# Gated linear attention and two feed-forward stages on one core: engine loops written out as straight programs with constant waits

## The chip, the cores and the metric

The kernel runs on one NeuronCore of one Trainium2 chip. Its engines are TensorE (PE: matmuls, weight loads and transposes, results in PSUM banks), VectorE (DVE), ScalarE (ACT), GpSimd (POOL) and SyncE (SP, which issues all DMAs here). Each runs its own program and they meet only at semaphores. The metric is the device time of one execution in microseconds (us), lower is better; the kernel before takes 1050.79 us, the median of three runs (1050.5 to 1051.42).

## The reference

What is computed, cut to what matters:

```python
def _attn_ref(q, k, v, f_logit):                 # 4 batches, 8 heads, 768 tokens, 48 wide
    f = 1.0 / (1.0 + np.exp(-f_logit))
    for t in range(S):
        state = f[:, :, t, :, None] * state + np.einsum('bhd,bhe->bhde', k[:, :, t], v[:, :, t])
        y[:, :, t] = np.einsum('bhd,bhde->bhe', q[:, :, t], state)
# x = y as [3072 tokens, 384]
h = x @ w_in                                     # 384 -> 2048
g = where(h >= 1, h, where(h <= -1, 0, (h + 1) ** 2 / 4))
x = g @ w_out                                    # 2048 -> 384
a = x @ w1; b = x @ w2                           # 384 -> 1024 each
out = ((a * b) @ w3) @ w_last                    # 1024 -> 1024 -> 384
```

## The kernel before

The 3072 tokens are cut into eight units of 384 tokens (half a batch, all heads). The recurrence is solved in chunks: products of gates over leaves of 4 tokens, then over blocks of 16 and 64, with small matmuls of 64-wide tiles for the scores inside a chunk and for the state's updates. Every large matmul is done in three fp32r products of a high and a low part (`in_parts`, L1079 to L1081 in the first part, L1301 to L1303 in the second), 128x384 each.

**First part.** `first_part` holds attention and the first feed-forward stage. Each engine has a program for a pass over one unit `u`, cut into 32 half steps (`HALVES`). A pass of PE does the feed-forward matmuls of unit u (`up(i)`: x times w_in into two PSUM banks in turn; `down(i)`: g times w_out into three) and, between them, the attention matmuls of unit u+1 in the order of `pe_slots`: transposes of q (L1006), k (L1001), leaf sums (L1011) and totals (L995); twelve `stage` groups of 16 score matmuls (L1027); three groups each of k rows (L1038), state updates (L1050), outputs y (L1063, L1067) and transposes of y (L1074). A pass ends with `up(0)` of the next unit, `down(15)` and `up(1)` of the next unit. ACT and DVE evacuate PSUM: per `up`, ACT does L613 and L616, DVE the gate L912, ACT the high part of g L622, DVE its low part L917, which `down` waits for. Attention groups take three PSUM banks in turn (`bank_of`, `wait_bank`): the second bank of y group n+1 is the first bank of y group n, which ACT copies out in L589. DVE copies the scores out with 36 masked copies a unit (L856). POOL and DVE prepare the leaves of unit u+2 in the same pass. The x of the next unit goes DVE L899, ACT L607 (high), DVE L906 (low), and `up(0)` waits for the last.

Ahead of the passes stands a prologue, written out: leaves of units 0 and 1, attention of unit 0, the product of w3 and w_last, and the splitting of the weights. Then `pe.Fori(0, UNITS - 1)` (L1153) runs seven passes on PE; DVE (L964) and ACT (L694) loop over six and have the seventh written out; POOL (L515) loops over six and SP (L419) over three pairs. In a loop the unit is a register, so each wait's value is worked out by register instructions (all waits pass L216). Where a matmul, or a masked copy of DVE, has no room for such a wait, an increment of a semaphore `passed` that nobody waits for stands ahead of it and carries the wait: PE at L1024, L1033, L1045 and L1057, DVE at L852 and L889. There are 21 a unit on PE and 37 on DVE, in the written-out prologue too.

**Second part.** `second_part` follows behind a barrier. For every unit: `up(f)` for a and b, ACT copies a (L1234), DVE multiplies (L1274), high and low part, `down(f)`. PE (L1335), DVE (L1291), ACT (L1257) and SP (L1213) loop over pairs of units, three times, and the last two units are written out. ACT's save waits for `out_free`, which SP increments once the store of that half has landed (`stored`). SP begins with six increments, L1205 to L1210, and PE's first matmul waits for the last of them.

Of the kernel before, what the change touches and what calls it, by code (L numbers as in the profile page):

```python
# [28 lines left out]
ACT = mybir.ActivationFunctionType  # L29
AX_X = mybir.AxisListType.X  # L30

P = 128
# [5 lines left out]
RING = 3  # L38
STATES = 5
HEAD_ROWS = 64  # L40

# [48 lines left out]
def first_part(nc, given):  # L90
# [15 lines left out]
    with ExitStack() as ctx:  # L106
# [85 lines left out]
        w_landed = [ctx.enter_context(nc.semaphore(f"w_landed{i}")) for i in range(KD + 2)]  # L192
        passed = ctx.enter_context(nc.semaphore("passed"))
        w_last_in, wl_hi, wl_lo, turned, turned_hi, turned_lo, joined, joined_ev, y_first_in = (
# [19 lines left out]
        def wait(eng, name, unit, n):  # L214

            eng.wait_ge(sems[name], unit * per_unit[name] + n)  # L216

        def later(unit):

            return not (isinstance(unit, int) and unit == 0)  # L220

# [90 lines left out]
        def first_tokens(n):  # L312

            return raw[:, n].rearrange("p h (j d) -> p j h d", j=LEAF)
# [29 lines left out]
        def _(sp):  # L344
            def rows(t, b, half):
                return t[b if isinstance(b, slice) else bass.ds(b, 1), :, half * UNIT:(half + 1) * UNIT, :]\
                    .rearrange("a h t d -> (a h) t d")
# [31 lines left out]
            def store(unit):  # L379
                sp.wait_ge(y_saved, unit + 2)  # L380
                sp.dma_start(middle[bass.ds(unit, 1)].rearrange("a p k t -> (a p) k t"), ys[:]).then_inc(middle_out, 16)
                sp.wait_ge(middle_out, unit * 16 + 16)
                sp.sem_inc(middle_free, 1)
# [34 lines left out]
            load_rows(0, 1, 1)  # L418
            with sp.Fori(0, B - 1) as b:  # L419
                for half in range(2):  # L420
                    load_ahead(b + 1, half, b * 2 + (half + 2))
                    load_rows(b + 1, half, b * 2 + (half + 2))
                    store(b * 2 + half)
            last = UNITS - 1
# [14 lines left out]
        def _(pool):  # L439
# [25 lines left out]
            def ahead(step, u):  # L465
                kind = step[0]
                if kind == "score0":
                    if isinstance(u, int):
                        tokens_in(pool, nc.gpsimd.tensor_copy, kj, 1, "k_in", u)
# [37 lines left out]
            for h in HALVES:  # L507
# [4 lines left out]
                for n in pieces_at(h):  # L512
                    if n % 2 == 0:
                        low_weights(pool, nc.gpsimd, n)
            with pool.Fori(0, UNITS - 2) as u:  # L515
                for h in HALVES:
                    for step in ahead_slots[h]:
                        ahead(step, u + 2)

        @block.scalar  # L520
        def _(act):
# [71 lines left out]
            def ahead(step, u):  # L593
                if step[0] == "gates":
                    wait(act, "f_in", u, 16 * LEAF)
                    if isinstance(u, int) and later(u):
                        wait(act, "tot_tr", u - 1, 1)
                        wait(act, "query4", u - 1, 4)
                    nc.scalar.activation(fj, first_tokens(0) if isinstance(u, int) else fj, ACT.Sigmoid)\
                        .then_inc(sems["gates"], 1)  # L600
# [33 lines left out]
            def save(u):  # L634
                wait(act, "g_mm", u, T1)
                for name in ("update_mm", "x_tr"):
                    wait(act, name, u + 1 if not isinstance(u, int) or u + 1 < UNITS else UNITS - 1, TT)
                if isinstance(u, int) and u + 1 == UNITS:
# [54 lines left out]

            with act.Fori(0, UNITS - 2) as u:  # L694
                iteration(u, True)
            iteration(UNITS - 2, False)
            for i in range(T1):
# [15 lines left out]
        def _(dve):  # L713
# [12 lines left out]
            def ahead(step, u):  # L726
                kind = step[0]
                if kind == "first_q" and isinstance(u, int):
                    tokens_in(dve, nc.vector.tensor_copy, qj, 2, "q_in", u)
# [39 lines left out]
            def main(step, u):  # L769
# [62 lines left out]
                elif kind == "read":  # L832
                    grp = step[1:]
                    kind, n, bank = grp[0], grp[-1], bank_of(*grp) if grp[0] != "y" else None
                    if kind == "stage" and n % 2:
# [7 lines left out]
                        for lag in range(LAGS):  # L843
                            a, b = LAG_AT[lag] * c, (LAG_AT[lag] + LAGS - lag) * c
                            for m in (n - 1, n):
# [4 lines left out]
                                else:  # L850
                                    wait(dve, "masked", u, count - 1)
                                dve.sem_inc(passed, 1)  # L852
                                got = bank_of("stage", st, m)[:, 0:PAIRS * W].rearrange(
# [7 lines left out]
                    elif kind == "update":  # L861
                        for c in (2 * n, 2 * n + 1):
# [19 lines left out]
                            else:  # L882
# [5 lines left out]
                                wait(dve, "last_sum", u, 3)  # L888
                                dve.sem_inc(passed, 1)  # L889
                                nc.vector.copy_predicated(state[:, 0].rearrange("p a n -> p (a n)"),  # L890
# [72 lines left out]

            with dve.Fori(0, UNITS - 2) as u:  # L964
                iteration(u, True)
            iteration(UNITS - 2, False)
            for i in range(T1):
# [14 lines left out]
        def _(pe):  # L982
            def attention(grp, u):
# [31 lines left out]
                elif kind == "stage":  # L1015
                    st = grp[1]
                    if n == 0:
# [4 lines left out]
                        else:  # L1022
                            wait(pe, "k_next", u, 1)
                    pe.sem_inc(passed, 1)  # L1024
                    for pair in range(PAIRS):
# [137 lines left out]
def second_part(nc, given):  # L1163
# [6 lines left out]
    with ExitStack() as ctx:  # L1170
# [15 lines left out]
        saved = sem("saved")  # L1186
        out_free = [sem(f"out_free{i}") for i in range(2)]
        stored = [sem(f"stored{i}") for i in range(2)]
# [6 lines left out]
        @block.sync  # L1195
        def _(sp):
            def load(unit, r):
                sp.dma_start(yf[r][:], middle[bass.ds(unit, 1)].rearrange("a p k t -> (a p) k t")).then_inc(y_in[r], 16)

            def store(unit, r):  # L1200
                sp.wait_ge(saved, unit + 2)
                sp.dma_start(out[bass.ds(unit * UNIT, UNIT), :].rearrange("(t p) n -> p t n", p=P), os_[:, r])\
                    .then_inc(stored[r], 16)

            sp.sem_inc(saved, 1)  # L1205
            for r in range(2):
                sp.sem_inc(out_free[r], 1)  # L1207
            sp.sem_inc(y_in[0], 16)  # L1208
            sp.sem_inc(sems["y_hi"], KD)  # L1209
            sp.sem_inc(sems["y_lo"], KD)  # L1210
            sp.wait_ge(middle_out, 16 * UNITS)
            load(1, 1)
            with sp.Fori(0, UNITS // 2 - 1) as b:  # L1213
                for r in range(2):
                    wait(sp, "y_lo", b * 2 + r, KD)
                    load(b * 2 + (r + 2), r)
                    store(b * 2 + r, r)
                    sp.wait_ge(stored[r], b * 16 + 16)
                    sp.sem_inc(out_free[r], 1)
            for r in range(2):  # L1220
                store(UNITS - 2 + r, r)
            for r in range(2):
                sp.wait_ge(stored[r], 16 * (UNITS // 2))

        @block.scalar
        def _(act):
# [12 lines left out]

            def save(u, r, before):  # L1240
# [6 lines left out]
            def unit(u, r, before, next_landed):  # L1247
                for f in range(T2):
                    a_copy(f, u)
                    if f:  # L1250
                        high(f - 1, u)
                    if f == HALF and next_landed is not None:
                        split(u + 1, 1 - r, next_landed)
                high(T2 - 1, u)
                save(u, r, before)

            with act.Fori(0, UNITS // 2 - 1) as b:  # L1257
                unit(b * 2, 0, b + 1, b * 16 + 16)
                unit(b * 2 + 1, 1, b + 1, b * 16 + 32)
            unit(UNITS - 2, 0, UNITS // 2, 16 * (UNITS // 2))  # L1260
            unit(UNITS - 1, 1, UNITS // 2, None)

        @block.vector
        def _(dve):
# [25 lines left out]

            with dve.Fori(0, UNITS // 2 - 1) as b:  # L1291
                unit(b * 2, 0, True)
                unit(b * 2 + 1, 1, True)
            unit(UNITS - 2, 0, True)
            unit(UNITS - 1, 1, False)

        @block.tensor
        def _(pe):
# [64 lines left out]
```

## Time and profile before

| | |
|---|---|
| median of three runs | 1050.79 us |
| the profiled execution | 1050.06 us, of which the span 1048.3 |
| PE busy | 962.6 us, 92% of the span |
| PE weight loads busy | 922.7 us, 88% |
| DVE, ACT, POOL busy | 610.8 (58%), 424.1 (40%), 194.1 (19%) |
| instruction packets fetched (queue q8) | 84, of 16 KB |
| PE's granted clock, 40 slices in tenths | 9995679999999999999999999999999999999999 |
| stages | prologue to 139.27, passes to 741, second part to 1043.6, then the last store |

Busy means that an engine works on an instruction; register, branch and semaphore instructions are not counted. A matmul's row gives 0.33 us though the next begins after 0.17, since matmuls are pipelined. Idle time of PE is what stands between its rows.

### The profile page before, as it was taken

To read this page: it belongs to the slowest core of one execution; us is meant where nothing else is said; L and a number is where in the kernel's file an instruction comes from. 1 tells how busy PE (TensorE), PEld (TensorE's weight loads), DVE (VectorE), ACT (ScalarE), POOL (GpSimd) and SP (SyncE) were. 2 spreads that over 40 slices of the span, in tenths; PEclk is the share of its full clock that TensorE was granted. 3 is DMA by queue.
4 is the path that set the end of the run, shared out by engine and by line. 5 is a ranking of instruction groups with operands and counts; after the bars stand their busy time and mean duration, and the time that the engine had idled before them with its cause. 6 is when DMAs were issued, how large, how long until landed. Compare 5 with 4: busy or idle time off the path is not lost. (4 is left out here: it accounts for less than half of the span.)

```text
span 1048.3 us, 23776 instructions
## 1 busy us (share of the span) xinstructions
PE 962.6 (92%) x9352; PEld 922.7 (88%) x9352; DVE 610.8 (58%) x1162; ACT 424.1 (40%) x886; POOL 194.1 (19%) x180
## 2 busy tenths in 40 slices
PE   2973479999999999999999999999999999999998
PEld 2972479889889899889889889899899999999998
DVE  3568957867867868868867867446322223222221
ACT  3242253463463463463463463357322222222222
POOL 4348602412412412402402410000000000000000
PEclk9995679999999999999999999999999999999999
DMA  9644034033033043043034010050100110110000
GB/s 266 215 105 139 1 57 59 3 82 57 3 83 56 3 88 50 4 91 47 5 78 58 3 48 1 3 196 31 68 24 23 45 45 0 45 45 0 24 23 23
DMA packets 105425, 57.59 MB, mean 55 GB/s; under 512 B 83056, under 2 KB 100976, under 8 KB 104816
## 3 DMA queue, kind: packets, MB, share of 16 engines
q1 hardware_dynamic: 105328, 56.11, 21.9%
q8 instruction: 84, 1.38, 0.6%
q14 instruction: 13, 0.11, 0.0%
HBM read 45.09 MB, written 11.01 MB: 54 GB/s over the span
## 5 line engine op out<-in xcount | busy, mean ns | idle before, releaser
L1274 DVE TENSOR_TENSOR product<-bank,a_copy 128x384 f32<-128x384 f32 x64 | 35.7, 558 | 224.1 <-PE bank L1303 224.1
L1079 PE MATMUL bank<-x_hi,w_in_hi 128*128 128x384 f32 x384 | 135.6, 353 | 4.8 <-DVE x_lo L906 4.8
L1079 PE MATMUL bank<-g_hi,w_out_hi 128*128 128x384 f32 x384 | 137.5, 358 | 0.0
L1301 PE MATMUL bank<-y_hi,w_hi 128*128 128x384 f32 x384 | 129.8, 338 | 2.4 <-SPq L1210 2.4
L1081 PE MATMUL bank<-x_hi,w_in_lo 128*128 128x384 f32 x384 | 130.1, 339 | 0.0
L1080 PE MATMUL bank<-x_lo,w_in_hi 128*128 128x384 f32 x384 | 129.9, 338 | 0.0
L1303 PE MATMUL bank<-y_hi,w_lo 128*128 128x384 f32 x384 | 129.8, 338 | 0.0
L1302 PE MATMUL bank<-y_lo,w_hi 128*128 128x384 f32 x384 | 129.7, 338 | 0.0
L622 ACT ACTIVATE g_hi<-gated 128x384 fp32r<-128x384 f32 x128 | 66.9, 523 | 155.0 <-DVE gated L912 154.9
L1080 PE MATMUL bank<-g_lo,w_out_hi 128*128 128x384 f32 x384 | 128.8, 335 | 0.0
L1081 PE MATMUL bank<-g_hi,w_out_lo 128*128 128x384 f32 x384 | 128.8, 335 | 0.0
L917 DVE TENSOR_TENSOR g_lo<-gated,g_hi 128x384 fp32r<-128x384 f32 x128 | 83.7, 654 | 46.6 <-ACT g_hi L622 45.9
L1234 ACT ACTIVATE a_copy<-bank 128x384 f32<-128x384 f32 x64 | 31.4, 490 | 188.2 <-PE bank L1303 188.2
L613 ACT ACTIVATE gated<-bank 128x384 f32<-128x384 f32 x128 | 62.1, 485 | 87.1 <-PE bank L1081 87.0
L912 DVE SCALAR_TENSOR_TENSOR gated<-bank,gated 128x384 f32<-128x384 f32 x128 | 70.8, 553 | 43.7 <-ACT gated L616 42.0
L856 DVE COPY_PREDICATED scores<-masks,bank 128x64 f32<-128x64 int32 (+2 forms) x288 | 73.5, 299 | 36.0 <-PE bank L1027 34.2
L1027 PEld LDWEIGHTS bank<-q_versions,k_cols 48*64 48x64 f32 x1536 | 68.6, 138 | 28.0 <-issue 28.0
L1027 PE MATMUL bank<-q_versions,k_cols 48*64 48x96 f32 x1536 | 79.2, 254 | 14.4 <-DVE scores L856 11.7
L475 POOL TENSOR_TENSOR y_leaf<-q_leaf,k_leaf 96x384 f32<-96x384 f32 x32 | 48.4, 1541 | 237.2 <-PE bank L1011 231.0
L1079 PEld LDWEIGHTS bank<-x_hi,w_in_hi 128*128 128x128 f32 x384 | 73.3, 191 | 8.9 <-issue 5.2
L1079 PEld LDWEIGHTS bank<-g_hi,w_out_hi 128*128 128x128 f32 x384 | 72.1, 188 | 5.0
L1301 PEld LDWEIGHTS bank<-y_hi,w_hi 128*128 128x128 f32 x384 | 72.7, 189 | 2.8 <-SPq L1210 2.8
(124 smaller groups left out, 1976.2 us busy)
## 6 DMA issues: line engine op xcount, KB each, us to landing
v_leaf<-in_v_dram SPq DMA_DIRECT2D x8, 576.0 KB, 6.1
v_rows<-in_v_dram SPq DMA_DIRECT2D x64, 72.0 KB, 2.5
middle<-middle_out SPq DMA_DIRECT2D x8, 576.0 KB, 2.8
out_dram<-out_rows SPq DMA_DIRECT2D x8, 576.0 KB, 3.0
w_rows<-in_moe_w_dram SPq DMA_DIRECT2D x8, 512.0 KB, 7.8
f_leaf<-in_f_logit_dram SPq DMA_DIRECT2D x24, 144.0 KB, 3.5
k_leaf<-in_k_dram SPq DMA_DIRECT2D x24, 144.0 KB, 3.5
q_leaf<-in_q_dram SPq DMA_DIRECT2D x24, 144.0 KB, 4.7
```

The costliest lines, as they stand in the source:

```text
L613: nc.scalar.activation(gt[:, i % RING], h_bank[i % 2][:, 0:UNIT], ACT.Relu, bias=0.5, scale=0.5)\
L622: nc.scalar.activation(g[0][:, i % RING], gt[:, i % RING], ACT.Copy).then_inc(sems["g_hi"], 1)
L856: nc.vector.copy_predicated(put[:, :, :, (lag + 1) * c:4 * c], msk[:, :, a:b].unsqueeze(1).to_broadcast([P, PAIRS, ns, b - a]), got[:, :, ...
L912: nc.vector.scalar_tensor_tensor(gt[:, i % RING], h_bank[i % 2][:, 0:UNIT], 1.0, gt[:, i % RING], ALU.max, ALU.min).then_inc(sems["gated"], 1)
L917: nc.vector.tensor_tensor(g[1][:, i % RING], gt[:, i % RING], g[0][:, i % RING].bitcast(F32), ALU.subtract)\
L1027: last = nc.tensor.matmul(bank[half_rows(ab), pair * W:(pair + 1) * W], kw[head_rows(ab), pair, n * CHUNK:(n + 1) * CHUNK], qv[head_rows(a ...
L1079: nc.tensor.matmul(o, w[0], b[0], start=first, stop=False)
L1080: nc.tensor.matmul(o, w[0], b[1], start=False, stop=False)
L1081: return nc.tensor.matmul(o, w[1], b[0], start=False, stop=last_)
L1301: nc.tensor.matmul(o, w[0], b[0], start=first, stop=False)
L1302: nc.tensor.matmul(o, w[0], b[1], start=False, stop=False)
L1303: return nc.tensor.matmul(o, w[1], b[0], start=False, stop=last_)
```

## The change

All `Fori` loops of the five engines become Python loops that are run when the program is built, so every engine's program is straight and each wait has a constant. The increments of `passed` go, in the prologue too, and their waits stand on the matmul or copy itself or on a wait ahead of it. `out_free` goes: ACT's save waits for `stored` directly, and SP no longer waits for the store before it goes on. The order of the work on each engine is as before, except that SP's last two units of the second part are of one form with the others.

```diff
-                sp.dma_start(middle[bass.ds(unit, 1)].rearrange("a p k t -> (a p) k t"), ys[:]).then_inc(middle_out, 16)
+                sp.dma_start(middle[unit], ys[:]).then_inc(middle_out, 16)
...
-            with sp.Fori(0, B - 1) as b:
-                for half in range(2):
-                    load_ahead(b + 1, half, b * 2 + (half + 2))
-                    load_rows(b + 1, half, b * 2 + (half + 2))
-                    store(b * 2 + half)
+            for unit in range(2, UNITS):
+                load_ahead(unit // 2, unit % 2, unit)
+                load_rows(unit // 2, unit % 2, unit)
+                store(unit - 2)
...
-            with pool.Fori(0, UNITS - 2) as u:
+            for u in range(UNITS - 2):
...
-            with act.Fori(0, UNITS - 2) as u:
-                iteration(u, True)
-            iteration(UNITS - 2, False)
+            for u in range(UNITS - 1):
+                iteration(u, u + 2 < UNITS)
...
                                     wait(dve, "masked", u, count - 1)
-                                dve.sem_inc(passed, 1)
...
-            with dve.Fori(0, UNITS - 2) as u:
-                iteration(u, True)
-            iteration(UNITS - 2, False)
+            for u in range(UNITS - 1):
+                iteration(u, u + 2 < UNITS)
...
                             wait(pe, "k_next", u, 1)
-                    pe.sem_inc(passed, 1)
...
                     wait(pe, "k_next", u, 2)
-                    pe.sem_inc(passed, 1)
...
                     wait(pe, "vb_in", u, per_unit["vb_in"])
-                    pe.sem_inc(passed, 1)
...
                     wait(pe, "state_new", u, 2 * n + 1)
-                    pe.sem_inc(passed, 1)
...
-            with pe.Fori(0, UNITS - 1) as u:
+            for u in range(UNITS - 1):
                 iteration(u)
...
             sp.sem_inc(saved, 1)
-            for r in range(2):
-                sp.sem_inc(out_free[r], 1)
...
-            with sp.Fori(0, UNITS // 2 - 1) as b:
-                for r in range(2):
-                    wait(sp, "y_lo", b * 2 + r, KD)
-                    load(b * 2 + (r + 2), r)
-                    store(b * 2 + r, r)
-                    sp.wait_ge(stored[r], b * 16 + 16)
-                    sp.sem_inc(out_free[r], 1)
-            for r in range(2):
-                store(UNITS - 2 + r, r)
+            for u in range(UNITS):
+                if u + 2 < UNITS:
+                    wait(sp, "y_lo", u, KD)
+                    load(u + 2, u % 2)
+                store(u, u % 2)
...
-                act.wait_ge(out_free[r], before)
+                if u >= 2:
+                    act.wait_ge(stored[r], 16 * (u // 2))
...
-            with pe.Fori(0, UNITS // 2 - 1) as b:
-                unit(b * 2, 0)
-                unit(b * 2 + 1, 1)
-            unit(UNITS - 2, 0)
-            unit(UNITS - 1, 1)
+            for u in range(UNITS):
+                unit(u, u % 2)
```

## Rows read from the trace of the kernel before

**Rows 1.** Busy by stretch: span; PE, PEld, DVE, ACT, POOL; clock; DMA share, GB/s.
```profile
144.70:220.90 76.20, 75.36 (x923) 70.57 (x921) 59.90 (x121) 37.94 (x82) 20.92 (x17) 1.00 0.25 41
...
536.10:613.90 77.80, 76.91 (x920) 72.15 (x921) 59.00 (x120) 36.94 (x79) 20.91 (x17) 0.98 0.26 42
...
741.57:1043.60 302.03, 301.99 (x1728) 301.67 (x1728) 76.05 (x149) 76.24 (x171) 0.00 (x0) 0.99 0.09 29
```

**Rows 2.** Waits of PE, 139 to 741 us: total, times, longest.
```profile
PE bank L1006 <- issue: 9.9, 6, 1.9
...
PE bank L1063 <- issue: 4.7, 5, 1.0
PE bank L1063 <- ACT y_rows L589: 1.6, 2, 0.8
```

**Rows 3.** Timeline of PE at the first back-edge: start, duration, row.
```profile
220.72 0.33 PE L1080 MATMUL bank<-x_lo,w_in_hi 128*128 128x384 f32 x1
220.90 0.34 PE L1081 MATMUL bank<-x_hi,w_in_lo 128*128 128x384 f32 x1
223.09 0.87 PE L1006 MATMUL bank<-ident,q_leaf 96*112 96x96 f32 x8 [1.85 <-issue]
...
224.07 0.42 PE L1079 MATMUL bank<-x_hi,w_in_hi 128*128 128x384 f32 x1
```

**Rows 4.** Branches of PE's two loops by line: ns min/median/max, first and last start.
```profile
L1153 PEldq COMPARE_BRANCH  x7: 83/4552/4737, 218.1 to 689.1; - x7
...
L1335 PEldq COMPARE_BRANCH  x3: 76/222/237, 815.8 to 965.9; - x3
```

**Rows 5.** Instruction packets, MB, share; 217.5 to 223, 741.5 to 968, 968 to 1043.6.
```profile
q8 instruction: 2, 0.03, 4.5%
...
q8 instruction: 3, 0.05, 0.1%
...
q8 instruction: 4, 0.07, 0.5%
```

**Rows 6.** Timeline of DVE at the same back-edge.
```profile
220.48 0.55 DVE L912 SCALAR_TENSOR_TENSOR gated<-bank,gated 128x384 f32<-128x384 f32 x1
...
221.71 0.56 DVE L917 TENSOR_TENSOR g_lo<-gated,g_hi 128x384 fp32r<-128x384 f32 x1 [0.69 <-ACT g_hi L622]
```

**Rows 7.** Timeline between y groups in the second pass, and the copy's own line.
```profile
278.44 0.53 ACT L589 ACTIVATE y_rows<-bank 128x192 f32<-128x192 f32 x2
...
279.21 0.33 PE L1063 MATMUL bank<-v_rows,scores 64*64 64x48 f32 x8 [0.98 <-issue]
...
L589 ACT ACTIVATE y_rows<-bank x48: 311/326/331, 117.5 to 680.9; 128x192 f32<-128x192 f32 x48
```

**Rows 8.** Timeline between y groups of unit 0, in the prologue.
```profile
117.57 0.35 DVE L880 TENSOR_TENSOR state<-decayed,bank 112x192 f32<-112x192 f32 x1
...
118.07 0.33 PE L1063 MATMUL bank<-v_rows,scores 64*64 64x48 f32 x8 [0.60 <-DVE state L880]
```

**Rows 9.** Timeline of PE around one stage group and around two in a row.
```profile
163.52 0.88 PE L1027 MATMUL bank<-q_versions,k_cols 48*64 48x96 f32 x16
...
165.82 0.34 PE L1081 MATMUL bank<-x_hi,w_in_lo 128*128 128x384 f32 x1
166.09 1.54 PE L1027 MATMUL bank<-q_versions,k_cols 48*64 48x96 f32 x32
```

**Rows 10.** Waits of PE's weight loads, 139 to 741 us.
```profile
PEld bank L1079 <- DVE x_lo L906: 2.1, 7, 0.3
```

**Rows 11.** Timeline of DVE in the prologue: one, two and all six copies.
```profile
94.22 0.36 DVE L856 COPY_PREDICATED scores<-masks,bank 128x192 f32<-128x192 int32 x1
...
94.22 0.62 DVE L856 COPY_PREDICATED scores<-masks,bank 128x192 f32<-128x192 int32 x2
...
94.22 1.44 DVE L856 COPY_PREDICATED scores<-masks,bank 128x192 f32<-128x192 int32 x6
```

**Rows 12.** The last increment of SP at the start of the second part, by line.
```profile
L1210 SPq EVENT_SEMAPHORE  x1: 17/17/17, 741.5 to 741.5; - x1
```

More of the change, by code:

```diff
@@ L39 @@
 STATES = 5
+STAGED = 2
 HEAD_ROWS = 64
@@ L192, in first_part @@
         w_landed = [ctx.enter_context(nc.semaphore(f"w_landed{i}")) for i in range(KD + 2)]
-        passed = ctx.enter_context(nc.semaphore("passed"))
         w_last_in, wl_hi, wl_lo, turned, turned_hi, turned_lo, joined, joined_ev, y_first_in = (
@@ L218, in later @@
         def later(unit):
-            return not (isinstance(unit, int) and unit == 0)
+            return unit > 0
         HALVES = range(2 * T1)
@@ L345, in rows @@
             def rows(t, b, half):
-                return t[b if isinstance(b, slice) else bass.ds(b, 1), :, half * UNIT:(half + 1) * UNIT, :]\
+                return t[b:b + 1, :, half * UNIT:(half + 1) * UNIT, :]\
                     .rearrange("a h t d -> (a h) t d")
@@ L467, in ahead @@
                 if kind == "score0":
-                    if isinstance(u, int):
+                    if u < STAGED:
                         tokens_in(pool, nc.gpsimd.tensor_copy, kj, 1, "k_in", u)
@@ L595, in ahead @@
                     wait(act, "f_in", u, 16 * LEAF)
-                    if isinstance(u, int) and later(u):
+                    if 0 < u < STAGED:
                         wait(act, "tot_tr", u - 1, 1)
                         wait(act, "query4", u - 1, 4)
-                    nc.scalar.activation(fj, first_tokens(0) if isinstance(u, int) else fj, ACT.Sigmoid)\
+                    nc.scalar.activation(fj, first_tokens(0) if u < STAGED else fj, ACT.Sigmoid)\
                         .then_inc(sems["gates"], 1)
@@ L636, in save @@
                 for name in ("update_mm", "x_tr"):
-                    wait(act, name, u + 1 if not isinstance(u, int) or u + 1 < UNITS else UNITS - 1, TT)
-                if isinstance(u, int) and u + 1 == UNITS:
+                    wait(act, name, min(u + 1, UNITS - 1), TT)
+                if u + 1 == UNITS:
                     act.wait_ge(middle_free, UNITS)
@@ L727, in ahead @@
                 kind = step[0]
-                if kind == "first_q" and isinstance(u, int):
+                if kind == "first_q" and u < STAGED:
                     tokens_in(dve, nc.vector.tensor_copy, qj, 2, "q_in", u)
@@ L888, in main @@
                                 wait(dve, "last_sum", u, 3)
-                                dve.sem_inc(passed, 1)
                                 nc.vector.copy_predicated(state[:, 0].rearrange("p a n -> p (a n)"),
@@ L1186, in second_part @@
         saved = sem("saved")
-        out_free = [sem(f"out_free{i}") for i in range(2)]
         stored = [sem(f"stored{i}") for i in range(2)]
@@ L1197, in load @@
             def load(unit, r):
-                sp.dma_start(yf[r][:], middle[bass.ds(unit, 1)].rearrange("a p k t -> (a p) k t")).then_inc(y_in[r], 16)
+                sp.dma_start(yf[r][:], middle[unit]).then_inc(y_in[r], 16)
             def store(unit, r):
                 sp.wait_ge(saved, unit + 2)
-                sp.dma_start(out[bass.ds(unit * UNIT, UNIT), :].rearrange("(t p) n -> p t n", p=P), os_[:, r])\
+                sp.dma_start(out[unit * UNIT:(unit + 1) * UNIT, :].rearrange("(t p) n -> p t n", p=P), os_[:, r])\
                     .then_inc(stored[r], 16)
             sp.sem_inc(saved, 1)
-            for r in range(2):
-                sp.sem_inc(out_free[r], 1)
             sp.sem_inc(y_in[0], 16)
@@ L1238, in high, with save @@
                 nc.scalar.activation(pp[0][:, f % RING], pf[:, f % RING], ACT.Copy).then_inc(sems["p_hi"], 1)
-            def save(u, r, before):
+            def save(u, r):
                 wait(act, "down_mm", u, T2)
-                act.wait_ge(out_free[r], before)
+                if u >= 2:
+                    act.wait_ge(stored[r], 16 * (u // 2))
                 for t in range(TT):
@@ L1245, in save, with unit @@
                 last.then_inc(saved, 1)
-            def unit(u, r, before, next_landed):
+            def unit(u, r):
                 for f in range(T2):
@@ L1251, in unit @@
                         high(f - 1, u)
-                    if f == HALF and next_landed is not None:
-                        split(u + 1, 1 - r, next_landed)
+                    if f == HALF and u + 1 < UNITS:
+                        split(u + 1, 1 - r, 16 * ((u + 1) // 2 + 1))
                 high(T2 - 1, u)
[L1255 to L1261, printed above, removed]
+                save(u, r)
+            for u in range(UNITS):
+                unit(u, u % 2)
         @block.vector
@@ L1289, in unit @@
                 low(T2 - 1, u)
[L1291 to L1295, printed above, removed]
+            for u in range(UNITS):
+                unit(u, u % 2, u + 1 < UNITS)
         @block.tensor
@@ L1333, in unit @@
                 down(T2 - 1, u)
-            with pe.Fori(0, UNITS // 2 - 1) as b:
-                unit(b * 2, 0)
-                unit(b * 2 + 1, 1)
-            unit(UNITS - 2, 0)
-            unit(UNITS - 1, 1)
+            for u in range(UNITS):
+                unit(u, u % 2)
 _INS = ["q", "k", "v", "f_logit", "moe_w_in", "moe_w_out", "moe2_w1", "moe2_w2", "moe2_w3", "moe2_w_out"]
```

## The prediction

> **What bounds the kernel now.** First the shares of busy time on the page: TensorE (PE) 92%, VectorE (DVE) 58%, ScalarE (ACT) 40%, so the time is PE's work plus PE's idle time. Then the busy time by stretch, one stretch per pass of the joint loop of the first part and one for the second part [rows 1]: inside a pass PE is busy 75.36 of 76.20 us, and in the second part 301.99 of 302.03. The loops of the second part thus hold nothing to be won; what can go lies between the passes, in about a microsecond inside each, and ahead of 139 us. Third the waits of PE from 139 to 741 us [rows 2]: 9.9 us in six pieces before the q transposes of L1006, "issue" (nobody released them), and seven pieces of 0.8 to 1.0 us before L1063. The reader should see that six is the number of times that a seven-pass loop jumps back.
>
> **Back-edges of PE's loop.** At the first one the last matmul of a pass starts at 220.90 and the next at 223.09; matmuls of that shape otherwise follow each other in 0.17 us [rows 3]. The compare-and-branch at L1153 takes 4.55 us in the median (83 ns where the loop ends); that of the second part's loop, L1335, 0.22 us [rows 4]. While PE's branch runs, two 16 KB instruction packets arrive [rows 5]. So the jump is a fetch of code, of which the matmuls already queued cover some 2.5 us. The exposed part: 9.9 us of idle, plus 6 x (0.33 - 0.17) = 1.0 us because a row lasts 0.33 us but the next could start after 0.17: **10.9 us**. A straight program has no jump, and this goes if nothing else is late. What would be late next? The first instruction behind the q and k transposes that waits for another engine is the third up projection, for the gate by DVE, 220.48 + 0.55 = 221.03 [rows 6]. Without the pause PE is there at 221.07 + (224.07 - 223.09) = 222.05, 1.0 us later. The down projection after it wants the low part of g, ready at 221.71 + 0.56 = 222.27, and PE reaches it nine matmuls of 0.17 us later, after 223.5. I take no new wait.
> The Trainium skill ("Advanced Engine Details and Errata", Control Flow Timing) has some 108 ns for a compare-and-branch; by it all six jumps would be worth 0.65 us and the forecast would be 10 us higher. "Runtime: NRT & Kernel Launch" (Instruction fetch mechanics) says instead that PE keeps 2,048 instructions and that a taken branch to code no longer held stalls for a fetch. The trace bears out the second: the pass of the first part (921 matmuls and as many weight loads, with its waits nearly 2,048) pays 4.55 us, that of the second part (two units of 216 matmuls and as many loads) 0.22.
>
> **Clock.** After the fifth back-edge the granted clock falls: its mean over that pass is 0.98 of full instead of 1.00, so 0.02 x 77.8 / 0.5 = some 3 us at the 1.2 GHz level instead of 2.4 GHz, and the pass takes 77.80 us against 76.20 [rows 1]. What came just before was the pause of the fifth jump. Without pauses of this kind I take the **1.5 us** back; the slow stretches at 139 and 741 us stay, since their pauses do.
>
> **The wait inside the y group.** The second y group needs the bank of the first, which ACT copies out. ACT's first copy starts at 278.44 and takes 0.31 us, end 278.75, but PE starts at 279.21, 0.46 us later [rows 7]. In this stretch PE's sequencer passes a two-semaphore wait, a register computation and the increment with the next register wait, one behind the other. Where the waits are constants (unit 0, increments still there) PE starts at 118.07 after a release at 117.57 + 0.35 = 117.92, so 0.15 us [rows 8]. Five of the seven gaps idle some 1.0 us like this one, two 0.8, which is 0.16 less and so 0.30 in place of 0.46 [rows 2]. So 5 x 0.31 + 2 x 0.15 = **1.9 us**. Bounds: 0.8 (the long ones only come down to 0.30) and 2.9 (ACT's copy too comes 0.15 us sooner, since ACT's copy of g before it no longer waits behind DVE's register work).
>
> **The increments and register work elsewhere on PE.** 21 increments a unit go here. A stage group of 16 matmuls lasts 0.88 us, and two in a row, with an increment between them, 1.54, so the second adds 0.66; the first 16, without the 0.24 us that a last matmul takes to end, make 0.88 - 0.24 = 0.64 [rows 9]. So an increment costs 0.02 us at most when the sequencer is ahead, and I count 0. The step from 165.82 to 166.09, 0.27 instead of 0.17, is there at all twelve changes per pass from full to 64-wide tiles; the groups with an increment are just the tiled ones, so the trace can't part the two by itself, but the missing cost between two tiled groups says that it is the tiles. It stays (rival 3).
>
> **DVE, ACT and POOL in the passes.** DVE is busy 60 of 76 us [rows 1], and its 36 increments and their register computations per unit only fill gaps. One place touches PE: before up(0) its weight load idles 0.3 us in each of seven passes, released by x_lo [rows 10]; half of that is the load's normal distance of 0.17 us, so 0.17 is lost. The chain x_sum, x_hi, x_lo behind it passes register waits on DVE. I take 0.1 of the 0.17 us, seven times: **0.7 us**, between 0 and 1.2.
>
> **Ahead of 139 us.** Waits are constants here already, but the 36 increments of the masked copies and PE's 21 stand in the program. DVE is the chain: from 68 to 100 us it is in work almost without a break, and PE waits for its copies. Six copies take 1.44 us from first to last. The second, whose wait is long met, starts 0.26 us after the first although that lasts 0.36, so the two overlap by 0.10 [rows 11]. The other four are smaller and wait for the copy but one before; if increments keep each back by about 0.04, the six need 1.28 without them. Six groups make 6 x 0.16 = 1.0 us. PE's own increments in this chain could add some 0.05 us each, six times; but behind 84 us the chain runs through POOL as well, and a shift may be eaten or doubled there. Bounds: six groups at 0.16 again on DVE's other copies and PE's increments above, the same 1.0 lost to a worse order below; I take **1.0 us**, from -1.0 to 2.5.
>
> **Between the parts and in the second.** PE's first matmul of part two, 741.57, is released by the last of six increments of SP; two of the six go. The sixth starts at 741.5 and takes 17 ns [rows 12], and PE's idle before it is 2.4 us in all; two of six in the last half microsecond are **0.1 us**, at most 0.2. Store and ACT's wait for the stored half have tens of us of room in a unit of 37.5, and the last two units are straight already; 0, and with that cover gone the price would be one store, 3 us.
>
> **Sum.** 10.9 + 1.5 + 1.9 + 0 + 0.7 + 1.0 + 0.1 = 16.1 us. The profiled execution took 1050.06, so 1034.0 for one like it; the runs' median, 1050.79, lies 0.73 higher: 1034.7. With all upper bounds 19.2 us go (1031.6), with the lower ones 10.9 + 1.5 + 0.8 + 0 - 1.0 + 0.1 = 12.3 (1038.5).
>
> **Rivals.**
> 1. The pause was cover: ACT and DVE use the 2 us to catch up, and without it PE waits for them at the top of each pass. For it: DVE ends its earlier work just before it gates at 220.48, and that gate is only 1.0 us ahead of PE. Against: the first pass starts with no pause and takes 76.20 us, of which PE is busy as in the others. Price: the six pauses shrink by only half or so, 6 x 0.9 = 5 us less: 1040.
> 2. Slower: code supply. Loops hold DVE's and ACT's code; straight, each pass must be fetched. If one fetch per pass isn't ahead of DVE, it stops for the 4.55 us that PE's jump shows, and PE, which wants 16 gates in a pass of 76 us, waits for nearly all of it: 7 x 4.5 = 31 us more, about 1066. It decides from the point where a block is asked for only when reached. Against: PE itself runs 76 us of straight code inside a pass with no such gap, and the straight units behind 968 us run without one on four packets, where the looped ones needed three for three times the work [rows 5]. The Trainium skill, "Advanced Engine Details and Errata", ISA Cache, gives DVE and ACT two lines of 256 instructions each, which would just hold a loop's body; no row here shows it for them.
> 3. The 0.1 us at 84 tile changes is the increment after all: 84 x 0.095 = 8.0 us more goes, 1026.7. For it only that both always come together.
> 4. The edits do nothing at the jump: the q group waits for something else at the same place. Then the jump's 10.9 and the clock's 1.5 stay, and 3.7 us go: 1047.1. Against: the first branch starts at 218.1 and takes up to 4.74 us, to 222.8, and PE restarts at 223.09 [rows 3, 4].
>
> **Chances.** Forecast 0.72, rival 1 0.14, rival 3 0.05, rival 4 0.04, rival 2 0.05. The range: 1031.6 to 1038.5 for the forecast, widened below by 0.6 for the prologue and above to 1041 to take in rival 1. A change of under 0.2%, 2.1 us, can't be told from none: faster 0.93, same 0.02, slower 0.05.
>
> **What would show it.** No gap of 2 us before L1006 and passes of 76 us end to end; no slow clock near 536; y gaps of 0.4 to 0.6 us of idle instead of 0.8 to 1.0; tile changes still 0.27 us; second part still 302.0 us for eight units; instruction packets up from 84 to 90 to 100 with no gaps beside them; PE's first up(0) about 1 us sooner. Wrong if "issue" gaps of a microsecond stay in PE, if DVE shows idle pieces of 4 us, or if gaps before L1079 name DVE's gate.

## The result and the profile after

The changed kernel takes 1033.11 us (median of four executions, 1031.52 to 1034.54), beside 1051.11 us for the kernel before in the same session (four, 1050.5 to 1051.77). The ratio is 0.9828, 95% interval 0.9811 to 0.9845, so 18.0 us are gone. The forecast was 1034.7, with a range of 1031 to 1041. The profiled execution took 1031.52 us with a span of 1029.4, against 1050.06 and 1048.3.

First the page of the changed kernel: instructions, busy times, PE's granted clock and the instruction packets.

```profile
span 1029.4 us, 21944 instructions
PE 959.8 (93%) x9352; PEld 921.6 (90%) x9352; DVE 598.0 (58%) x1162; ACT 422.5 (41%) x886; POOL 192.3 (19%) x180
PEclk9995579999999999999999999999999999999999
...
q8 instruction: 74, 1.21, 0.5%
```

PE's work is the same; its idle time is what went. The view by stretch, same columns as [rows 1], for the first and the sixth pass and the second part:

```profile
141.63:217.80 76.17, 75.42 (x922) 70.65 (x921) 59.28 (x122) 38.03 (x82) 20.50 (x17) 1.00 0.25 41
522.80:599.03 76.23, 75.49 (x922) 70.69 (x921) 59.05 (x121) 38.14 (x83) 20.49 (x17) 1.00 0.25 48
724.25:1024.34 300.09, 300.09 (x1728) 300.09 (x1728) 76.06 (x149) 76.27 (x170) 0.00 (x0) 1.00 0.09 30
```

A pass now runs from one q transpose to the next in 76.2 us, with nothing between two passes; the reduced clock of the sixth pass [rows 1] is not in this profile (the experiments show that this is no gain of the change). The waits of PE from 136 to 724 us, where [rows 2] had six "issue" pieces, 9.9 us in sum (the 4.8 us piece is the first up projection, in both kernels):

```profile
PE bank L1070 <- DVE x_lo L902: 5.7, 7, 4.8
PE bank L1054 <- issue: 4.2, 7, 0.6
```

PE at the place of the first back-edge. The q transposes (L1001 now, L1006 before) follow the last matmul of up(1) after 0.18 us instead of 2.19 [rows 3], and the up projection behind them starts without an idle piece:

```profile
217.69 0.34 PE L1072 MATMUL bank<-x_hi,w_in_lo 128*128 128x384 f32 x1
217.87 0.82 PE L1001 MATMUL bank<-ident,q_leaf 96*112 96x96 f32 x8
218.53 0.49 PE L996 MATMUL bank<-ident,k_leaf 96*112 96x96 f32 x4
218.80 0.42 PE L1070 MATMUL bank<-x_hi,w_in_hi 128*128 128x384 f32 x1
```

Between the y groups of the second pass, answering [rows 7]: ACT's first copy ends at 273.16 + 0.31 = 273.47, and PE starts 0.10 us later, where it was 0.46.

```profile
273.16 0.53 ACT L588 ACTIVATE y_rows<-bank 128x192 f32<-128x192 f32 x2
...
273.57 0.33 PE L1054 MATMUL bank<-v_rows,scores 64*64 64x48 f32 x8 [0.59 <-issue]
```

PE's weight loads ahead of up(0), answering [rows 10]; this wait grew. Behind it up(0) of the first pass, in the kernel before and in the changed one:

```profile
PEld bank L1070 <- DVE x_lo L902: 3.0, 7, 0.5
```
```profile
215.92 0.34 PE L1081 MATMUL bank<-g_hi,w_out_lo 128*128 128x384 f32 x1
216.26 0.45 PE L1079 MATMUL bank<-x_hi,w_in_hi 128*128 128x384 f32 x1
```
```profile
212.57 0.34 PE L1072 MATMUL bank<-g_hi,w_out_lo 128*128 128x384 f32 x1
213.06 0.44 PE L1070 MATMUL bank<-x_hi,w_in_hi 128*128 128x384 f32 x1 [0.15 <-DVE x_lo L902]
```

Six masked copies of DVE in the prologue, answering the last of [rows 11] (1.44 us before):

```profile
93.63 1.27 DVE L853 COPY_PREDICATED scores<-masks,bank 128x192 f32<-128x192 int32 x6
```

By stage, in the two profiles, from the start of one stage's first matmul to that of the next:

| stretch | before | after | gone |
|---|---|---|---|
| start to first up(0) | 139.27 | 137.02 | 2.25 |
| up(0) to the first q transposes | 5.48 | 4.61 | 0.87 |
| six passes | 471.16 | 457.40 | 13.76 |
| from there to the second part | 125.66 | 125.22 | 0.44 |
| second part, first to last matmul | 301.65 | 300.09 | 1.56 |

The distances from matmul to matmul that make up the six passes: the six jumps sum to 11.90 us before and 1.04 after, so 10.86 went; the y gaps went from 1.02 to 1.19 us each to 0.81, so 1.99 in six passes and 2.2 in seven; the distance ahead of up(0) rose from 0.345 to 0.49, so 0.87 of the gain was lost again. 13.76 - 10.86 - 1.99 + 0.87 = 1.8 is left over, most of it the clock of the sixth pass.

### The profile page after: what moved, and what is told of

It reads as the page before. It is cut to its first block and busy times, and to the rows that moved or that the text cites. A ratio compares the mean times of both kernels' runs of the same rounds, so it can differ in the third digit from the quotient of the medians.

```text
span 1029.4 us, 21944 instructions
## 1 busy us (share of the span) xinstructions
PE 959.8 (93%) x9352; PEld 921.6 (90%) x9352; DVE 598.0 (58%) x1162; ACT 422.5 (41%) x886; POOL 192.3 (19%) x180
## 5 line engine op out<-in xcount | busy, mean ns | idle before, releaser
L621 ACT ACTIVATE g_hi<-gated 128x384 fp32r<-128x384 f32 x128 | 66.9, 523 | 145.3 <-DVE gated L908 144.8
L913 DVE TENSOR_TENSOR g_lo<-gated,g_hi 128x384 fp32r<-128x384 f32 x128 | 83.7, 654 | 39.9 <-ACT g_hi L621 39.1
L853 DVE COPY_PREDICATED scores<-masks,bank 128x64 f32<-128x64 int32 (+2 forms) x288 | 66.0, 296 | 44.1 <-PE bank L1021 44.1
```

The lines of the kernel that those rows point to most:

```text
L621: nc.scalar.activation(g[0][:, i % RING], gt[:, i % RING], ACT.Copy).then_inc(sems["g_hi"], 1)
L853: nc.vector.copy_predicated(put[:, :, :, (lag + 1) * c:4 * c], msk[:, :, a:b].unsqueeze(1).to_broadcast([P, PAIRS, ns, b - a]), got[:, :, ...
L913: nc.vector.tensor_tensor(g[1][:, i % RING], gt[:, i % RING], g[0][:, i % RING].bitcast(F32), ALU.subtract)\
```

## The experiments

Ratios are to the kernel before, timed beside on the same chip, with 95% intervals. Its median was 1050.81 us beside again, straight_incs, pe_straight and pe_loop, 1048.53 beside y_early and again2, and 1051.04 beside the rest; across these three groups ratios are compared, not times. Against these medians the changed kernel gains 16.7 us (again) and 15.3 (again2), beside the 18.0 of the result, so its gain is known to a microsecond or two.

| kernel | median us (range, count) | ratio |
|---|---|---|
| again | 1034.07 (1031.81 to 1034.69, 5) | 0.9842 [0.9823, 0.9861] |
| straight_incs | 1037.38 (1035.69 to 1038.68, 5) | 0.9879 [0.9860, 0.9898] |
| straight_dve_incs | 1036.2 (1035.68 to 1037.14, 4) | 0.9861 [0.9841, 0.9881] |
| pe_straight | 1039.0 (1036.03 to 1039.78, 6) | 0.9893 [0.9876, 0.9910] |
| pe_loop | 1045.7 (1043.77 to 1048.1, 12) | 0.9957 [0.9945, 0.9969] |
| leaf_late | 1037.76 (1037.36 to 1037.99, 5) | 0.9875 [0.9858, 0.9891] |
| four_units | 1035.03 (1032.98 to 1036.33, 5) | 0.9845 [0.9826, 0.9864] |
| y_apart | 1034.43 (1033.99 to 1035.23, 5) | 0.9845 [0.9828, 0.9862] |
| y_early | 1044.83 (1041.26 to 1050.56, 12) | 0.9961 [0.9943, 0.9978] |
| again2 | 1033.24 (1031.16 to 1034.28, 5) | 0.985 [0.9827, 0.9872] |

**Again, and again2.** The changed kernel, unedited.

> The changed kernel as it is, for a second profile and more rounds. Three places moved other than forecast: the prologue gave 2.2 us instead of 1.0, the second part ran 1.6 us shorter because its clock did not fall, and the wait for x_lo grew from 0.34 to 0.49 us a pass. If the first two are properties of the program, up(0) starts near 137.0 us again and the first unit of the second part takes 37.6 us; if they are chance from run to run, up(0) moves by a microsecond or two and the first unit takes 39.2 in this profile. The x_lo wait should be 0.49 us in both cases. Time 1032 to 1034.

> The changed kernel unchanged, beside y_early on the same chip, for a direct comparison and for what varies by chance in the prologue and in the clock of the second part: 1032 to 1035, passes of 76.2 us, y gaps of 0.81 us, x_lo starts 0.44 to 0.50 us after the matmul ahead of it; start of the first up projection anywhere from 137 to 138.5.

Passes of 76.2 us and y gaps of 0.81 us came back. Two things did not stay the same from execution to execution: the first q transposes started at 141.63, 143.31 and 141.61 us (changed kernel, again, again2), and the second part's first unit took 37.62, 39.19 and 37.65 us. In the 39.19 its first matmuls ran at the lower clock, as in the kernel before. So 1.6 us of the profiled difference is this, and not the change. The stretch from up(0) to the first q transposes varies in the same way: 4.61, 5.30 and 4.53 us.

**The loop's jump: pe_straight and pe_loop.** The first is the kernel before with PE's loop of the first part alone written out:

```diff
-            with pe.Fori(0, UNITS - 1) as u:
+            for u in range(UNITS - 1):
                 iteration(u)
```

> The kernel before with only PE's loop of the first part written out; all other engines keep their loops and register waits, all increments stand. My theory: jump 10.9 and the slow clock behind the fifth jump 1.5 go, and of the y gap the register step on PE (0.1 to 0.3 us a pass, some 1 us); x_lo's wait stays. 1037 to 1039. Rival, the pause was cover for DVE and ACT: gaps before up projections appear and the time stays above 1042. Rival, the other engines' loops matter too: above 1040 without such gaps.

The second is the changed kernel with that loop, and PE's increments, put back:

```diff
-            for u in range(UNITS - 1):
+            with pe.Fori(0, UNITS - 1) as u:
                 iteration(u)
...
                     wait(pe, "k_next", u, 2)
+                    pe.sem_inc(passed, 1)
```

> The changed kernel with only PE's loop of the first part put back, with PE's increments, which its register waits need; DVE, ACT, POOL and SP straight and DVE without increments. My theory: six gaps of 1.3 to 1.9 us idle come back before the q transposes, with a compare-and-branch of about 4.5 us, y gap 1.0 to 1.2 us start to start, prologue still short: 1046 to 1048. If the other engines' straight programs carried a good part, it would stay below 1043.

The waits of PE from 144.8 to 600 us, five boundaries, in pe_straight and then in pe_loop:

```profile
PE bank L1063 <- ACT y_rows L589: 3.7, 6, 0.6
```
```profile
PE bank L1002 <- issue: 7.6, 5, 1.6
PE bank L1059 <- issue: 4.8, 6, 0.8
```

Writing out this one loop takes 11.8 us (1050.81 to 1039.0): the jumps' 10.9 and the y gaps' 2.0, less 0.8 at x_lo, make 12.1. Putting it back costs 1045.7 - 1034.07 = 11.6, and in that are PE's increments in the prologue, about a microsecond (below). The branch line of pe_loop, form as [rows 4], repeats the kernel before's jump with everything else straight:

```profile
L1149 PEldq COMPARE_BRANCH  x7: 83/4352/4447, 216.7 to 684.7; - x7
```

The slow clock does not come back with the jumps: in pe_loop's profile the granted clock stays at 2.4 GHz from 142 us to the end of the second part, with six pauses of 1.6 to 1.8 us beyond the normal distance, and the sum of pe_straight above needs no clock term. So the 3.4 us at 1.2 GHz in the sixth pass of the kernel before (536.8 to 540.2) was there in one profile and not in the other, and no run shows that the change takes it away.

The y gaps are 0.84 us in pe_straight (ACT and DVE still looped) and 1.01 in pe_loop, against some 1.12 before and 0.81 after: most of that gain is PE's own register step, the rest ACT's and DVE's. It is not the increment: straight_incs, below, has PE's increments back and gaps of 0.81. And the distance ahead of up(0) is 0.47 us in most passes of pe_straight but stays at 0.344 in pe_loop, although DVE has no register waits there. So DVE's constants gained nothing at x_lo, and straight PE code lost 0.13 us a pass.

**The increments: straight_incs and straight_dve_incs.** The changed kernel with the increments of `passed` back on PE and DVE, and with DVE's alone:

```diff
                     wait(pe, "state_new", u, 2 * n + 1)
+                    pe.sem_inc(passed, 1)
...
                                     wait(dve, "masked", u, count - 1)
+                                dve.sem_inc(passed, 1)
```

> Straight programs, but all increments of the passed semaphore back, on PE and on DVE, with constant waits. My theory: the jumps and register work bring nearly all. Then passes of 76.3 us without a gap before the q transposes, the y gap 0.9 instead of 0.81 us start to start (one more sequencer step), six masked copies again in 1.44 us, up(0) about 1 us later than with the increments gone; time 1034 to 1036. Rival (increments cost at each tile change): passes 84 x 0.095 / 7 = 1.1 us longer than without and the time 8 us more, 1041.

> Straight programs with the increments back on DVE alone, PE without. With both back the passes did not change and the start of up(0) came 3.6 us later than in one profile of the changed kernel, 4.6 than in the other. My theory: DVE's are the costly ones, since DVE is the chain of the prologue: most of the 3 us are here, 1036 to 1037, six copies in 1.44 us, up(0) at 140 to 141.5. Rival: PE's increments, met while PE is woken by each copy group, hold most of it: then 1034 to 1035 and up(0) at 138 to 139.

In both, passes take 76.2 us and the tile change stays at 268 ns, with the increment and without. The 3.3 us by which straight_incs is slower than again (3.9 by the ratios) stand ahead of the passes. With all increments up(0) first starts at 141.59 us, and at 139.27 and 141.06 in the kernel before and pe_straight; without them it starts at 136.3 to 139.0 in seven profiles; with DVE's alone at 139.72, with PE's alone (pe_loop) at 138.64. The theory for straight_incs had 1034 to 1036 and is missed by 1.4 us, since the prologue's price was set too low. DVE's increments alone make 2.0 us by the ratios (0.9861 against 0.9842); at these intervals that split is rough. Six copies of straight_incs; those of straight_dve_incs take 1.44 us too:

```profile
96.54 1.44 DVE L855 COPY_PREDICATED scores<-masks,bank 128x192 f32<-128x192 int32 x6
```

**The wait for x_lo: leaf_late.** DVE's last product of the leaves (L755, 1.34 us) stands ahead of x_lo; here it comes a half step later.

```diff
-        VALUES_AT, LEAF_LAG_AT, LEAF_ADD_AT = 20, 29, (30, 30)
+        VALUES_AT, LEAF_LAG_AT, LEAF_ADD_AT = 20, 30, (30, 30)
```

> The changed kernel with the leaf sums' lag product on DVE and POOL one half step later (30 instead of 29), so that on DVE it no longer stands ahead of x_lo. The x_lo wait rose to 0.44 to 0.49 us start to start. Theory A, DVE's order sets it: x_lo starts when ACT's x_hi is done, 0.18 us sooner, and the wait falls to about 0.3 us, 7 x 0.17 = 1.2 us less, 1032.5. Theory B, the chain x_sum and x_hi on ACT sets it alone: wait 0.45 to 0.49 as before and no change of time. Theory C: the lag product is then late for the leaf adds and the gate of the next pass, and a gap appears before the third up projection.

The wait did shrink, to 0.26 to 0.31 us from matmul to matmul, as theory A had it, but a gap came ahead of the third up projection, as theory C had it: all passes but the first grew to 77.1 us and the kernel is 3.5 us slower than again by the ratios (0.9875 against 0.9842). The timeline of leaf_late, DVE and PE, at the top of the third pass:

```profile
290.84 1.35 DVE L755 TENSOR_TENSOR score_lags<-v_leaf,leaf_scores 96x1152 f32<-96x1152 f32 x1
292.29 3.03 DVE L764 TENSOR_TENSOR y_leaf<-y_leaf,score_lags 96x1152 f32<-96x1152 f32 x3
295.24 0.55 DVE L908 SCALAR_TENSOR_TENSOR gated<-bank,gated 128x384 f32<-128x384 f32 x1
...
295.84 0.44 PE L1070 MATMUL bank<-x_hi,w_in_hi 128*128 128x384 f32 x1 [0.33 <-DVE gated L908]
```

What DVE does later in a pass pushes its gate into the next pass. In the changed kernel this gate is ready at 294.06 us and PE's third up projection starts at 295.04, so there is 1.0 us of room; the product of 1.35 us, now ahead of the gate, is more than that, and PE waits.

**The y groups: y_apart and y_early.** The half steps of the second y group (y_apart), and of the third update and the first y group (y_early):

```diff
-... UPDATE_AT, Y_AT, X_AT = ... (22, 22, 24), (23, 23, 26), ...
+... UPDATE_AT, Y_AT, X_AT = ... (22, 22, 24), (23, 24, 26), ...    # y_apart
+... UPDATE_AT, Y_AT, X_AT = ... (22, 22, 23), (22, 23, 26), ...    # y_early
```

> The changed kernel with the second y group one half step later (24 instead of 23), so that nine feed-forward matmuls stand between it and the first. The wait of 0.81 us start to start for ACT's copy is then covered. Theory: it falls to the 0.27 of a tile change, but the group pays two such changes more (in 0.1, and out, about 0.1): 0.81 less 0.04 that a group in a row would cost anyway, less 0.3: about 0.4 us a pass, 7 passes, 3 us; 1030 to 1031. Rival: x and its chain to x_lo get later by up to 1.6 us and the wait before up(0) takes it back: no gain or 1 to 2 us slower.

> The changed kernel with the third state update moved from half step 24 to 23 and the first y group from 23 to 22 on TensorE. In the changed kernel the second y group starts 0.81 us after the last matmul of the first (bank copy by ScalarE), 7 times; with only the second group moved the wait came back ahead of the third. Theory A (both waits come from the order: with the update earlier the state is ready and the bank copied long before): the two gaps go, 7 x 0.65 = 4.5 us less, about 1029.5. Theory B (VectorE sets the time here: the updates' results come when it gets to them, wherever TensorE asks): a wait of 0.6 to 1 us appears at another place of the same pass, passes stay 76.2 us and the time 1033 to 1035.

In y_apart the gap ahead of the second group went and one ahead of the third came, and passes stayed at 76.2 us:

```profile
282.33 0.33 PE L1054 MATMUL bank<-v_rows,scores 64*64 64x48 f32 x8 [0.62 <-DVE state L886]
```

So no gain came (ratio 0.9845 against again's 0.9842). The theory missed; the rival had the right time but the wrong place, since the wait moved to DVE's state and hardly to up(0) (0.50 to 0.55 us).

In y_early a gap of 0.77 us stayed ahead of a y group, the distance ahead of up(0) doubled to 0.96 and a new one, 1.16 us of idle, opened at the top of every pass but the first; passes take 78.2 us, as with the loop. Both theories had it wrong: theory B named the mechanism, but not its size. The timeline of y_early, DVE and PE:

```profile
295.54 3.03 DVE L764 TENSOR_TENSOR y_leaf<-y_leaf,score_lags 96x1152 f32<-96x1152 f32 x3 [2.23 <-POOL score_lags L500]
298.49 0.55 DVE L908 SCALAR_TENSOR_TENSOR gated<-bank,gated 128x384 f32<-128x384 f32 x1
...
299.09 0.45 PE L1070 MATMUL bank<-x_hi,w_in_hi 128*128 128x384 f32 x1 [1.16 <-DVE gated L908]
```

DVE's leaf additions waited 2.23 us for POOL's product and, being in order, held the gate up. How the earlier update delays POOL was not followed; that DVE and POOL set the time at this place is what the rows show.

**Size of the loop's body: four_units.** PE's second part as two trips over four units instead of eight straight ones:

```diff
-            for u in range(UNITS):
-                unit(u, u % 2)
+            with pe.Fori(0, UNITS // 4) as b:
+                for n in range(4):
+                    unit(b * 4 + n, n % 2)
```

> The changed kernel with PE's program of the second part as a loop of two trips over four units: 1,728 matmuls and weight loads and some 60 others in the body, one jump. The loop of two units (some 900) jumped in 0.22 us, that of the first part (some 1,945) in 4.55. If what counts is that the body fits in 2,048 instructions of PE's memory, the jump takes 0.2 us and leaves no gap: time as the changed kernel's, 1033 to 1034. If less than that is kept, because code is also read ahead or in whole blocks, the branch takes 4 to 5 us and a gap of about 2 us stands before the fifth unit: 1035 to 1036.

The branch line of four_units (one taken at 874.1, one not taken), and two matmuls after it, from the timeline of PE:

```profile
L1314 PEldq COMPARE_BRANCH  x2: 83/1865/3647, 874.1 to 1026.4; - x2
```
```profile
877.92 0.44 PE L1280 MATMUL bank<-y_hi,w_hi 128*128 128x384 f32 x1 [1.16 <-issue]
...
881.14 0.45 PE L1282 MATMUL bank<-y_hi,w_lo 128*128 128x384 f32 x1 [0.52 <-issue]
```

A body of 4 x 216 matmuls and as many weight loads, some 1,790 instructions with its waits (1,778 in the trace), pays 3.65 us in the branch; a body of half that paid 0.22 [rows 4], and the first part's had 1,931 in the trace. PE's units at the jump take 38.83 and 38.43 us instead of 37.52 from start to start, so one jump costs 2.2 us: 1.3 ahead of the first matmul, and most of the rest 3.2 us later, where a matmul starts 0.85 us after the one ahead of it. The ratio is that of again to 0.0003; this verdict rests on the profile, not on the time.

## Why the prediction was right

| term of the sum | forecast | measured |
|---|---|---|
| six back-edges | 10.9 | 10.86 by the gaps |
| clock after the fifth | 1.5 | not shown: some 1.6 in this pair of profiles, 0 in pe_loop |
| waits in the y group | 1.9 | 2.2 |
| increments in the passes | 0 | 0 |
| x_lo | 0.7 | -0.9 (-0.7 in again and again2) |
| prologue | 1.0 | 2.25 in the profile to first up(0), 3.3 by straight_incs |
| between the parts | 0.1 | 0.12 (2.77 to 2.65 us) |
| second part | 0 | 0; 1.6 in the profile by chance |

The main step held in size and mechanism, and pe_straight and pe_loop show it. That the whole came so near is luck in part. Three terms were off and cancel: the prologue gave some 2.3 us more than forecast, x_lo took 0.9 instead of giving 0.7, and the clock's 1.5 is not shown. What the runs show makes 10.9 + 2.2 - 0.9 + 3.3 + 0.1 = 15.6 us, against 18.0, 16.7 and 15.3 in the three comparisons; 18.0 is the highest of them, and up to 2.4 us of it have no cause here.

**The clock was no term of the loop.** The step "Without pauses of this kind I take the 1.5 us back" laid the slow clock to the fifth pause because that stood ahead of it. pe_loop has the same pauses and no slow clock in its passes. Of the twelve pauses in the two profiles one had a slow clock behind it, so the sign "no slow clock near 536" came true without showing anything.

**The y groups.** "Five of the seven gaps idle some 1.0 us" misread the waits: four idle 0.97 to 0.98 us and three 0.80 to 0.83, since the mean of 4.7 us over five hides a shorter one. Its own working would then have given 1.7 us. All seven came down to 0.59, with PE 0.10 us behind the copy where I took 0.15, so 2.2; within the stated bounds.

**The prologue was sized too low.** The single price was right: six copies take 1.27 us where I forecast 1.28. Wrong was the count: "Six groups make 6 x 0.16 = 1.0 us" took DVE's copies alone, and PE's increments and what the shorter chain saves further on were left to the upper bound. straight_incs shows 3.3 us in all, above my bound of 2.5. The 0.87 us behind up(0) in the table of stages is not part of it: there the clock is still at 1.2 GHz for a time that varies between executions of the same kernel (4.53 to 5.30 us for the stretch).

**The sign of x_lo was wrong.** I took 0.1 of 0.17 us for DVE's register waits. pe_loop shows that they were worth nothing there. What moved the wait is PE, which arrives earlier with straight code; DVE works almost without a break (0.13 us at most) from 280.8 us to the end of x_lo. It is not the missing pause, and so not rival 1's mechanism: the first pass begins without a pause in both kernels, and there too the distance grew, from 0.34 to 0.49 us in the rows above (0.34 in pe_loop's first pass). The y gap of that same pass fell from 1.05 to 0.81 us, so PE is 0.24 us earlier, while up(0) starts 71.51 us behind the first q transpose before and 71.42 after: DVE's chain sets it, and only 0.09 us of the 0.24 is kept.

**The step on what would be late next held.** I had DVE's gate 1.0 us ahead of PE at the third up projection, and it is (294.06 against 295.04 us). leaf_late and y_early show how little that is: a half step's change costs 3.5 or some 11 us.

**Rivals.** Rival 1 fell: at the six places of the pauses PE's matmuls follow each other after 0.17 us. Rival 2 (code supply of DVE and ACT) fell: the waits of PE show no piece of 4 us in the passes. The trace before had a row for it that I did not use: the branches of DVE's and ACT's loops (L964, L694) took 50 to 67 and 40 to 45 ns, so none of their jumps stalled; writing these loops out had nothing to win at the jumps, and it cost nothing. Rival 3 fell with straight_incs: 268 ns at the tile change with and without an increment. Rival 4 fell with pe_straight: writing out this loop and nothing else removes the gap at the jump.

**The signs.** Passes of 76 us, no slow clock in the sixth pass, y idle of 0.59 and tile changes of 0.27 us came as written. Up(0) came 2.25 us sooner, not about 1, and the second part took 300.1 us, not 302.0, by its clock. Instruction packets missed: I wrote 90 to 100 and there are 74. pe_straight has 68 against 84, and pe_loop 90 against 74; so the rest written out does add 6, but PE's loop of the first part fetches 16 packets more, over its six jumps, than the same code straight, and I had left those out.

**The body's size.** "With its waits nearly 2,048" explained the miss of the first part's loop by PE's buffer being just too small. The Trainium skill's figure of 2,048 instructions for PE ("Runtime: NRT & Kernel Launch", Instruction fetch mechanics), read as the prediction reads it, would have four_units' body of some 1,790 fit and jump cheaply; the run shows 3.65 us, so by this trace the figure is no test of whether a loop's jump is cheap. That section ties the stall to another limit, a target outside "the current 2-page window"; with its 256 instructions a block, the body of some 900 would stall too, and it paid 0.22 us. The limit lies between some 900 and some 1,790 here; which rule sets it stays open.

## What to carry to other kernels

Read the idle time of the bounding engine at a loop's boundary and the duration of its branch row together: a long branch (4.5 us) hidden in part by queued work still cost 1.8 us a trip here, and writing the loop out gave it back. A constant in place of a register wait pays only where the sequencer is the last to arrive, which in the passes was the y group alone; an increment left out paid in the prologue, in DVE's chain. When the bounding engine gets faster, look at the engine that is next: at x_lo DVE took back 0.9 of the y group's 2.2 us, and two moves of a half step that looked free cost 3.5 and 11 us. And before a slow clock is booked as a cost of a pause, look at a second profile with the same pauses.

## What the runs showed of the hardware

A taken branch of PE took 0.22 us with a body of some 900 instructions, 3.65 us with some 1,790 and, in the median, 4.35 to 4.55 us with the first part's. With some 900 no matmul came late; with the first part's body 1.4 to 2.0 us a jump were exposed, the rest being covered by matmuls already queued, and 2.2 us with some 1,790. Behind an idle of 2.3 to 2.4 us ahead of the second part, PE's granted clock was at 1.2 GHz for 3.4 us in eight of the twelve profiles here and at 2.4 GHz in four, also between executions of the same kernel: the first unit took 39.1 to 39.2 or 37.6 us. Increments between PE's groups cost nothing while its sequencer is ahead (76.2 us a pass with 21 of them or none), but 0.17 us in six copies of DVE in a chain that it bounds.
